# Turning the scaled keys through DRAM and VectorE instead of TensorE in a gated linear attention and MLP kernel

## What was changed

For chunks 0 to 4 of batches 1 to 3 the TensorE transposes and ScalarE's copy are left out. SyncE stores the scaled keys (128 partitions x 512 elements) to DRAM, waits for the store, and reads them back with four DMAs, one for each group of 32 partitions, in pieces of 32 elements (128 bytes), so that one VectorE transpose of 32x32 blocks over the whole 128x512 tile, in slot 3c+4, gives the turned keys. The store and the reads of chunk c are issued behind the loads of chunk c+1; those of chunk 0 of batch 1 between the sixth and seventh weight pieces. Batch 0 stays as it was.

```diff
--- before.py
+++ after.py
@@ -54,10 +54,13 @@
     NG = S // TG
     YN = NCH // 2
     RING = 4
+    BL = 32
+    NBL = P // BL
     assert S % P == 0 and DM % P == 0 and NIT >= 3 * NCH + 5 and HALF <= 512 and CW == 3
 
     z_dram = [nc.dram_tensor(f"z_scratch_{x}", (B, DM, S), F32).ap() for x in "hl"]
     y_dram = nc.dram_tensor("y_scratch", (S, DM), F32).ap()
+    k_dram = [nc.dram_tensor(f"k_scratch{i}", (P, NPR * P), F32).ap() for i in range(2)]
 
     ctx = ExitStack()
     with ctx:
@@ -124,6 +127,7 @@
         inv_p = sb("inv_p", [P, NPR, P], F32, chunked)
         q_sc = [sb(f"q_sc{i}", [P, NPR, P], F32, chunked) for i in range(2)]
         k_row = sb("k_row", [P, NPR, P], F32, chunked)
+        k_cut_sb = [sb(f"k_cut_sb{i}", [P, NPR * P], F32, chunked) for i in range(2)]
         chunked.close()
 
         recur = ExitStack()
@@ -176,6 +180,7 @@
         blocks_set = sem("blocks_set")
         k_scaled, q_scaled = sem("k_scaled"), sem("q_scaled")
         kr_t, k_rows = sem("kr_t"), sem("k_rows")
+        k_stored, k_cut = sem("k_stored"), [sem(f"k_cut{i}") for i in range(2)]
         scores, masked = sem("scores"), sem("masked")
         kv_done, state_sum, states = sem("kv_done"), sem("state_sum"), sem("states")
         y_done = sem("y_done")
@@ -241,6 +246,8 @@
         for c in range(NCH):
             SLOTS[3 * c + 3] += [("scores", c), ("turned", c)]
             SLOTS[3 * c + 5] += [("kv", c), ("out", c)]
+        for c in range(NKV):
+            SLOTS[3 * c + 4].append(("turn_k", c))
         for c in range(NCH):
             SLOTS[3 * c].append(("decays", c))
             SLOTS[3 * c + 1].append(("ends", c))
@@ -269,6 +276,16 @@
         def attn_of(b, c):
             return attn_2 if is_first(b) and c % 2 else attn
 
+        def cut_of_k(c, i):
+
+            src = k_dram[c % 2].rearrange("(j d) (p i t) -> i d p j t", d=BL, i=NBL, t=BL)[i]
+            return k_cut_sb[c % 2][i * BL:(i + 1) * BL, :].rearrange("d (p j t) -> d p j t", j=NBL, t=BL), src
+
+        def cuts_of_k(b, c):
+
+            before = (NKV + 1 - c % 2) // 2
+            return 16 * NBL * (before * (b - 1) + c // 2 + 1)
+
         def edges_of(b):
 
             if is_first(b):
@@ -301,8 +318,9 @@
                     wait(sp, kr_t, c - 2)
                 else:
                     wait(sp, scores, NCH * b + c - 1)
-                    sp.sem_inc(passed, 1)
-                    wait(sp, kr_t, NKV * b + max(c - 1, 0))
+                    if isinstance(b, int) and c < 2:
+                        sp.sem_inc(passed, 1)
+                        wait(sp, kr_t, NKV)
                 sp.sem_inc(passed, 1)
                 half_loads(k_t, k_of(b, c), k_here, b, c)
 
@@ -315,12 +333,27 @@
                 f_load(b, c)
                 k_load(b, c)
                 q_load(b, c)
+                if c and not (c == 1 and isinstance(b, int)):
+                    turned_k(b, c - 1)
 
             def values_load(b, c):
                 at = slice(c * P, (c + 1) * P)
                 wait(sp, y_done, NCH * b + c - 1)
                 sp.sem_inc(passed, 1)
                 sp.dma_start(v_nat[c % 2][:, :], v_rows[b, at, :]).then_inc(v_here[c % 2], 16)
+
+            def turned_k(b, c):
+                m = NKV * (b - 1) + c
+                wait(sp, k_scaled, NCH * b + c + 1)
+                sp.sem_inc(passed, 1)
+                sp.dma_start(k_dram[c % 2], k_of(b, c)[:, :, :].rearrange("r p t -> r (p t)")).then_inc(k_stored, 16)
+                wait(sp, k_rows, NKV * b + max(c - 1, 0))
+                sp.sem_inc(passed, 1)
+                wait(sp, k_stored, 16 * (m + 1))
+                sp.sem_inc(passed, 1)
+                for i in range(NBL):
+                    to, src = cut_of_k(c, i)
+                    sp.dma_start(to, src).then_inc(k_cut[c % 2], 16)
 
             def weight_load(n):
                 wait(sp, (even_lo, odd_lo)[n % 2], n // 2)
@@ -372,7 +405,10 @@
             weight_load(3)
             chunk_loads(1, 1)
             values_load(1, 1)
-            for n in range(4, EARLY_PIECES):
+            for n in (4, 5):
+                weight_load(n)
+            turned_k(1, 0)
+            for n in range(6, EARLY_PIECES):
                 weight_load(n)
             for c in range(2, NCH):
                 chunk_loads(1, c)
@@ -538,19 +574,15 @@
                             mm = pe.matmul(dst[:, p * P:(p + 1) * P], k[rows, p, :], q[rows, p, :],
                                            start=True, stop=True)
                     mm.then_inc(scores, 1)
-                if what == "turned" and c + 1 < NCH:
-                    if is_first(b):
-                        wait(pe, k_rows, c)
-                    else:
-                        wait(pe, states, NKV * b + c)
+                if what == "turned" and c + 1 < NCH and is_first(b):
+                    wait(pe, k_rows, c)
                     for p in range(NPR):
                         mm = pe.transpose(at0[:, p * P:(p + 1) * P], k_of(b, c)[:, p, :], ident[:, :])
                     mm.then_inc(kr_t, 1)
                 if what == "kv" and c + 1 < NCH:
                     wait(pe, v_here[c % 2], 16 * (NCH // 2 * b + c // 2 + 1))
                     wait(pe, k_rows, NKV * b + c + 1)
-                    if is_first(b):
-                        wait(pe, states, c)
+                    wait(pe, states, NKV * b + c)
                     for i in range(H):
                         p, h = divmod(i, 2)
                         rows = slice(h * HP, (h + 1) * HP)
@@ -784,7 +816,7 @@
                     for h, head in enumerate(ROW_HALVES):
                         act.activation(state_blocks[head, :, h * D:(h + 1) * D], state[head, :, :],
                                        ACT.Copy).then_inc(blocks_set, 1)
-                if what == "scores" and c + 1 < NCH:
+                if what == "scores" and c + 1 < NCH and is_first(b):
                     wait(act, kv_done, NKV * b + c)
                     wait(act, kr_t, NKV * b + c + 1)
                     act.activation(k_row[:, :, :], at0[:, :].rearrange("p (a t) -> p a t", a=NPR),
@@ -1035,6 +1067,10 @@
                     wait(dve, blocks_set, 2 * m)
                     dve.tensor_tensor(state[:, :, :], kv, p_ends[:, c, :].unsqueeze(2).to_broadcast([P, NPR, D]),
                                       ALU.mult).then_inc(states, 1)
+                if what == "turn_k":
+                    wait(dve, kv_done, NKV * b + c)
+                    wait(dve, k_cut[c % 2], cuts_of_k(b, c))
+                    dve.transpose(k_row[:, :, :].rearrange("t p r -> t (p r)"), k_cut_sb[c % 2][:, :]).then_inc(k_rows, 1)
                 if what == "judge_p":
                     wait(dve, ends_kept, NCH * (b + 1))
                     wait(dve, counted, b)
```

## The program it belongs to

```python
# attention: q, k, v, f_logit are (4, 8, 768, 48)
f = 1.0 / (1.0 + np.exp(-f_logit))
for t in range(S):
    state = f[:, :, t, :, None] * state + np.einsum('bhd,bhe->bhde', k[:, :, t], v[:, :, t])
    y[:, :, t] = np.einsum('bhd,bhde->bhe', q[:, :, t], state)
x = y.transpose(0, 2, 1, 3).reshape(B, S, H * D)
# first MLP: w_tok1 (768,256), w_tok2 (256,768), w_ch1 (384,1536), w_ch2 (1536,384)
h = np.maximum(x.transpose(0, 2, 1) @ w_tok1, 0.0) @ w_tok2
u = x + h.transpose(0, 2, 1)
z = u + np.maximum(u @ w_ch1, 0.0) @ w_ch2
# second MLP: w_in (384,1024), conv_w (3,1024), w_out (1024,384)
h = np.maximum(z @ w_in, 0.0)
conv_out = depthwise convolution of h over the sequence with conv_w, 3 taps
out = (h * sigmoid(conv_out)) @ w_out
```

## The kernel as it stood

| what | us |
|---|---|
| time, median of 3 executions | 675.14 (673.1 to 675.65) |
| span of the profiled execution | 673.7 |
| TensorE (PE) busy | 664.1, 99% |
| VectorE (DVE) busy | 384.3, 57% |
| ScalarE (ACT) busy | 243.1, 36% |
| GpSimd (POOL) busy | 143.5, 21% |
| TensorE's share of the chain that ended last | 96% |

### Profiler output for the unedited kernel

How to read it: one execution, slowest core, us unless ns; L and a number is a source line. 1 busy time by engine, 2 the same in 40 slices (tenths; PEclk the granted TensorE clock), 3 DMA queues, 4 the chain that set the end, 5 groups by cost and what they waited for, 6 DMA issues and landing times.

```text
span 673.7 us, 13138 instructions
## 1 busy us (share of the span) xinstructions
PE 664.1 (99%) x5158; PEld 642.7 (95%) x5158; DVE 384.3 (57%) x546; ACT 243.1 (36%) x508; POOL 143.5 (21%) x135
## 2 busy tenths in 40 slices
PE   7999999999999999999999999999999999999997
PEld 6899999999999999999999999999999999999997
DVE  7868766414644732445572331312886866866865
ACT  3565433323333422323332221121453543543533
POOL 6631242401322231122242234061020000000000
PEclk9799999999999999999999999999999999999999
DMA  7595523105122210512211254130013203200102
GB/s 174 145 242 151 127 51 92 37 1 165 37 67 53 73 36 10 168 48 59 59 49 36 87 219 147 39 118 1 1 70 142 71 1 140 71 1 1 70 1 72
DMA packets 51789, 52.77 MB, mean 78 GB/s; under 512 B 4272, under 2 KB 46512, under 8 KB 51728
## 3 DMA queue, kind: packets, MB, share of 16 engines
q1 hardware_dynamic: 50816, 48.78, 24.0%
q0 software_dynamic: 912, 3.16, 1.6%
HBM read 37.76 MB, written 14.16 MB: 77 GB/s over the span
## 4 chain that ended last, share of the span: by engine, by line
PE 96%; DVE 1%; ACT 1%; DMA 0%; SPq 0%; issue 0%; POOL 0%; DVEq 0%; POOLq 0%
PE bank L518 82%; PE bank L538 4%; PE bank L568 3%; PE bank L557 2%; PE bank L575 2%; PE bank L547 2%; PE bank L616 1%; DMA f_raw<-in_f_t 0%; SPq L289 0%; DVE conv_acc L1251 0%; DVE w_tok_l L1060 0%; ACT w_tok_h L803 0%; POOL k_raw L461 0%; DVE inv_p L1014 0%; DVE p_sb L1007 0%
## 5 line engine op out<-in xcount | busy, mean ns | idle before, releaser
L1137 DVE SCALAR_TENSOR_TENSOR h_l<-bank,h_h 128x384 fp32r<-128x384 f32 x96 | 52.4, 550 | 167.2 <-ACT h_h L885 167.2
L885 ACT ACTIVATE h_h<-bank 128x384 fp32r<-128x384 f32 x96 | 47.2, 491 | 190.8 <-PE bank L518 190.8
L518 PE MATMUL bank<-h_h,w_ch_h 128*128 128x384 f32 x288 | 100.4, 349 | 0.0
L518 PE MATMUL bank<-h_h,w_ch_l 128*128 128x384 f32 x288 | 96.6, 335 | 0.0
L518 PE MATMUL bank<-u_h,w_ch_l 128*128 128x384 f32 x288 | 96.4, 335 | 0.0
L518 PE MATMUL bank<-u_l,w_ch_h 128*128 128x384 f32 x288 | 96.3, 334 | 0.0
L518 PE MATMUL bank<-u_h,w_ch_h 128*128 128x384 f32 x288 | 96.3, 334 | 0.0
L457 POOL TENSOR_TENSOR q_sc<-q_raw,p_sb 128x512 f32<-128x512 f32 x24 | 30.9, 1287 | 174.0 <-DVE p_sb L1007 171.5
L518 PE MATMUL bank<-h_l,w_ch_h 128*128 128x384 f32 x288 | 65.5, 335 | 0.0
L1251 DVE SCALAR_TENSOR_TENSOR conv_acc<-h_sb,conv_sb,conv_acc 128x768 f32<-128x768 f32 x62 | 63.8, 1029 | 2.2
L518 PE MATMUL bank<-w_out_h,g_h 128*128 128x384 f32 x192 | 64.3, 335 | 0.1
(11 more groups left out here) (121 smaller groups left out, 1202.9 us busy)
## 6 DMA issues: line engine op xcount, KB each, us to landing
f_raw<-in_f_t SPq DMA_DIRECT2D x48, 96.0 KB, 2.7
q_raw<-in_q_t SPq DMA_DIRECT2D x48, 96.0 KB, 2.6
k_raw<-in_k_t SPq DMA_DIRECT2D x48, 96.0 KB, 2.6
v_nat<-in_v_rows SPq DMA_DIRECT2D x24, 192.0 KB, 2.7
stage<-in_moe_w_ch SPq DMA_DIRECT2D x6, 768.0 KB, 5.3
z_scratch_h<-stage SPq DMA_DIRECT2D x24, 192.0 KB, 1.9
z_scratch_l<-z_out SPq DMA_DIRECT2D x24, 192.0 KB, 1.9
z_h<-z_scratch_h SPq DMA_DIRECT2D x4, 1152.0 KB, 5.4
```

Of the source, the lines that this page charges most:

```text
L518: mm = pe.matmul(dst, stationary(a), moving(c), start=start and n == 0, stop=stop and n == len(parts_) - 1, **kw)
L885: act.activation(h2_hl[0][n % 2][:, :], mix[3 + n % 2][:, 0:HALF], ACT.Relu).then_inc(h2_hi, 1)
L1137: dve.scalar_tensor_tensor(h2_hl[1][n % 2][:, :], mix[3 + n % 2][:, 0:HALF], 0.0, h2_hl[0][n % 2][:, :].bitcast(F32), ALU.max, ALU.subtrac ...
```

## Forecast, written ahead of the run

TensorE was taken as the bound: 675.1 us less 8.8 for the removed transposes gives 666.3, plus 1.5 added after weighing a late seventh weight piece makes 667.8 us, range 664.8 to 674.0 us.

## Measured

The edit cost 1.8% of the run time.

| | before | after |
|---|---|---|
| time, median of 4 runs each, us | 674.1 (672.5 to 675.7) | 686.4 (683.6 to 689.6) |
| span of the profiled execution, us | 673.7 | 687.2 |
| TensorE busy, us | 664.1 | 664.8 |
| VectorE busy, us | 384.3 | 391.2 |
| ScalarE busy, us | 243.1 | 234.3 |

The ratio is 1.018, with a 95% interval of 1.014 to 1.022.

What follows compares the result with a forecast made beforehand.

Steps and rivals of the forecast that it cites:

- about 2 us of slack: New path per chunk: about 12 us until TensorE wants the turned keys, less 9 to 10 us round trip and 0.65 us transpose.
- is busy only 57%: VectorE's busy share, given beside the 0.65 us block transpose when finding about 2 us of slack.
- The deadline: Third chunk of batch 1: scaled keys ready at 198.3 us, wanted turned at 210.8, some 0.6 earlier without transposes: about 12 us.
- The rows called batch 1 there: Profile rows behind the deadline, 198.3 and 210.8 us, which the prediction assigned to the third chunk of batch 1.
- The rival that was priced: 128-byte pieces cost twice, reads land late, VectorE stands waiting; 15 chunks lose 2 us, gain 0.6: about 696 us; slower 0.12.
- the 9 to 10 us allowed: Round trip through DRAM per chunk: store 2 us, four reads 4.6 us, plain load 2.5 us, with the issues.
- The 8.8 us: Saving claimed on TensorE's chain: four key transposes, 0.59 us per chunk, removed from 15 groups in batches 1 to 3.
- TensorE is the bound: Whole span: TensorE busy 99%, 96% of the chain that ended last, no gaps between groups in the channel-tile loop.
- The late seventh weight piece: Batch 1: issued behind the first chunk's reads, its rounding can come late and cost TensorE 1 to 2 us once.
- the 0.65 us estimated from a mask: VectorE's block transpose of the keys, taken to cost about what one 128x512 mask does.

## Afterwards

### Why the prediction was wrong: VectorE's own order was left out

The main cause: the changed kernel took 686.4 us, 12 us over the 674.1 before, because VectorE's block transpose of chunk 3 (the "turn" of its keys) stood behind 3.0 us of residual sums, 1.3 us of masks and 3.6 us of scans in the order of its program. TensorE waited for it 3.82, 3.88 and 3.88 us in batches 1, 2 and 3, and ran 5.9 us slower in all behind these waits, against the 6 us that the removal of its own transposes gave. With that one transpose moved ahead of the residual sums the kernel took 672.3 us.

**The step that failed.** The prediction compared the time at which the data would be there with the time at which TensorE wanted them, and found about 2 us of slack. It took VectorE to be free at that point, since it "is busy only 57%". That is a mean over the span. In the channel tiles after the halfway point of batch 2 VectorE works without a gap from 224.8 to 233.5 us, and that is where chunk 3's turn was put. The data had been there since about 224 us, an estimate from the issue of the last read and the median 2.6 us to landing. The deadline was worked out for chunk 2 and taken to hold for all fifteen. (The rows called batch 1 there are of batch 2; the mistake changes no number.) For chunk 2 it does hold, though barely, and there too it is VectorE's order that sets the time: its transpose ended at 215.53 + 0.69 = 216.22 us and TensorE came at 216.63, 0.4 us of slack and not 2 (VectorE's row in the timeline and TensorE's in the chain of the kernel after):

```profile
215.53 0.69 DVE L1073 STREAM_TRANSPOSE k_row<-k_cut_sb 128x512 f32<-128x512 f32 x1
216.63 0.60 PE bank L589 x16
```

**The rival that was priced.** The strongest way to the other side was named as pieces of 128 bytes that cost twice the estimate, with 2 us lost in each of 15 chunks. The direction was right, the cause wrong. With the store and the reads taken out and the transpose left in its place the kernel still took 686.5 us and the wait was still 3.88 us. With the store and the reads added to the kernel before, it took 675.3 us, ratio 1.0017 (0.999 to 1.0045). The round trip was seen directly where VectorE was made to wait for it: from the scaled keys to the last piece 7.5 us for chunk 3 of batch 2 and 9.5 us for that of batch 1, where the store alone took 4.2 us, within the 9 to 10 us allowed. It was seen beyond them once, 11.7 us for chunk 1 of batch 1 in a version with idle products in TensorE's long waits, where the store took 6.8 us. There and in the best version below, late reads cost TensorE 0.4 and 0.9 us, once each, so the path has little to spare in places, but it is not where the 12 us came from. The Trainium skill, "DMA: Bandwidth & Descriptors", section "Why small descriptors are slow (HBM only)", says that each packet carries a fixed overhead inside the DMA engine; no run here isolates it, and with these pieces beside the old transposes none of it reached the end, as the 1.0017 shows.

**The size of the gain.** The 8.8 us were 15 times the 0.59 us of the transposes' row. Taken out with nothing in their place they gave 6.0 to 6.4 us. The products behind them went from 6.25 to 6.45 us, so 0.2 us of each row came back: 15 x 0.39 = 5.9 us. The profile of the kernel before held this already: its sixth chunk has no transposes, and there the 36 products after the scores took 6.45 us.

```profile
243.38 1.09 PE bank L538 x16
244.47 6.45 PE bank L518 x36
```

**What a wait costs.** Nothing was allowed for a colder TensorE. After each of the three long waits it ran slower: the groups behind them took 2.8, 1.6 and 1.5 us more than those of other chunks, and the granted clock was 0.76 over 7.2 us in batch 2, between the levels of 1.2 and 2.4 GHz, where it had been 1.00 ahead of the wait. With each wait filled by idle products (4.02 us each, ending 0.2 to 0.3 us after the turned keys were there) the slower groups were gone and the kernel took 682.3 us, 4.1 us less. The Trainium skill, "TensorE: Matmul & The Clock Gate", section "What's actually happening", has the clock throttled by default and released by activity; the trace agrees, with 0.76 behind the wait against 1.00 in the same place when it was filled.

**The sum of the profiled executions.** Three long waits 11.6 us, one at chunk 0 of batch 1 of 1.2 us, slower products 5.9 us, the transposes' gain -6.0 us (from the kernel without them): 12.7 us. The attention of batch 0, which the change does not touch, was 1.2 us longer in this execution, at a granted clock of 0.83 against 0.87 in nearly the same stretch. Together 13.9 us, beside 687.2 - 673.7 = 13.5 us of the spans.

**What was right.** TensorE is the bound, and the way round it is worth having. The late seventh weight piece was seen as a price of 1 to 2 us in batch 1; ScalarE did wait 3.3 us for it, but no wait of TensorE was traced to it. The wait that TensorE had there, 1.2 us at chunk 0, was for the turned keys, and without the store and the reads it was still 1.1 us. The VectorE transpose took 0.69 us, against the 0.65 us estimated from a mask.

**What beats both.** Fourteen of the fifteen turns stay on VectorE, chunk 3 in the gap ahead of the residual sums where the reads have landed by then (batches 2 and 3) and behind them in batch 1, and TensorE keeps chunk 0 of batch 1. At the same granted clock this took 667.1 us against 672.9 before, 0.9% faster, and 0.6 us more than the kernel with nothing in place of the transposes; its trace still has waits of 0.3 us for a low half and of 0.9 us for a late round trip.

### What to carry to other kernels

When work is moved to an engine off the critical path, lay it into that engine's timeline at each place where it will run, and ask what stands ahead of it there; its busy share over the span says nothing of any one place, and a deadline met in one round of a loop may be missed in the round that carries an extra step. Price the removal of a group from the place in the same trace where that group is already absent, not from its own row. And count a wait of a bound TensorE dearer than its length: here one of 3.8 to 3.9 us cost 5.4 to 6.6.

### What the runs showed of the hardware

A read of a 64 KB block in 512 pieces of 128 bytes landed 2.6 us after its issue (median of 60), no later than the 2.8 us of plain loads of 96 KB; but issuing four took the queue 2.6 us, 0.65 us each, against 0.4 us for a plain load. The store of 256 KB ahead of them took 2.1 us in the median of 15, and 5.7 us at the longest; what made single ones long was not tried.

The two groups of times come from the first 38 us. These are the first stretches of two executions, the kernel before and then that kernel with the round trip added; the stretches after them stand at 1.00 in both.

```profile
0.00:38.40 38.40, 33.46 (x506) 30.06 (x506) 30.08 (x47) 19.52 (x51) 23.53 (x35) 0.87 0.66 171
```

```profile
0.00:38.40 38.40, 32.19 (x522) 29.20 (x523) 30.90 (x49) 21.56 (x55) 26.29 (x38) 1.00 0.73 191
```

The granted clock is 0.87 in one and 1.00 in the other, for nearly the same instructions, and the spans are 673.7 and 670.8 us. All ten kept profiles part this way: over their first 38.4 us the six executions of the lower group stand at 0.82 to 0.87 and the four of the upper group at 0.96 to 1.00. Why an execution falls into one group or the other was not tried.
